# The low part of k for six jobs of batch 0: made by VectorE in place of POOL

### Which function is being tuned?

```python
def _attn_ref(q, k, v, s):                 # (4, 8, 576, 64), s (4, 8, 576)
    scores = scale * np.matmul(q, k.transpose(0, 1, 3, 2))
    cum = np.cumsum(np.maximum(s, 0.0), axis=-1)
    bias = -(cum[:, :, :, None] - cum[:, :, None, :])
    scores = np.where(causal, -1000000000.0, scores + np.minimum(bias, 0.0))
    scores = scores - np.max(scores, axis=-1, keepdims=True)
    attn = np.exp(scores)
    attn = attn / (np.sum(attn, axis=-1, keepdims=True) + 1e-09)
    return np.matmul(attn, v).astype(np.float32)

x = attention, as (2304, 512)
h = np.maximum(np.maximum(x @ w1, x @ w2), x @ w3)     # 768 wide
y = h @ w_out                                           # 512 wide
out = ((y @ w_a) * (y @ w_b)) @ w_out2                  # 1536 wide, then 512
```

### What does the change do?

`K_FIRST` is the first job whose low part of k is made by POOL. It goes from 2 to 8 (`LATER` is 2, `PARTIAL` is 8). All uses of it follow: POOL's `split_k` runs for jobs 8 to 31, VectorE's for jobs 0 to 7, the wait of the score matmuls and of the reload of `qk_raw` goes to the semaphore of the engine that makes the part, and POOL's `normalise` no longer waits for its own `split_k` in these slots. On VectorE, `split_k` stands in the slots of the first chunk behind the maximum of the up-matmuls and, for a job of three tiles, behind the reciprocal, and ahead of the low parts of the second and third transposed tile.

```diff
 QK_RING = 3
 
 LATER = FIRST[0] + 1
-K_FIRST = LATER
+K_FIRST = PARTIAL
```

### What did one profiled run look like?

How to read it: one execution, slowest core, us unless ns; L and a number is a source line. 1 busy time by engine, 2 the same in 40 slices (tenths; PEclk the granted TensorE clock), 3 DMA queues, 4 the chain that set the end, 5 groups by cost and what they waited for, 6 DMA issues and landing times.

```text
span 926.3 us, 16765 instructions
## 1 busy us (share of the span) xinstructions
PE 903.0 (97%) x5992; PEld 890.5 (96%) x5992; DVE 600.8 (65%) x1274; ACT 475.2 (51%) x1075; POOL 362.7 (39%) x464
## 2 busy tenths in 40 slices
PE   6799999999999999999999999999999999999998
PEld 5698999999999999999999999999999999999998
DVE  6788688766665666653334887885776774776750
ACT  4777777775755666543223544542544442444420
POOL 6799766655434454520012223231224231223200
PEclk9999999999999999999999999999999999999999
DMA  7553322231212212000032432221321121121101
GB/s 234 177 186 112 97 76 75 87 97 41 84 42 61 69 61 68 32 2 29 10 117 67 134 105 88 69 81 60 101 90 47 48 68 65 50 69 46 47 1 69
DMA packets 29329, 70.85 MB, mean 76 GB/s; under 512 B 3376, under 2 KB 14688, under 8 KB 29152
## 3 DMA queue, kind: packets, MB, share of 16 engines
q1 hardware_dynamic: 29248, 69.78, 23.7%
HBM read 59.88 MB, written 9.88 MB: 75 GB/s over the span
## 4 chain that ended last, share of the span: by engine, by line
PE 93%; DVE 3%; issue 2%; ACT 1%; DMA 1%; SPq 0%; ACTq 0%; DVEq 0%
PE bank L1664 27%; PE bank L1507 25%; PE bank L1671 16%; PE bank L1527 8%; PE bank L1458 6%; PE bank L1488 5%; PE bank L1474 5%; DMA f_qk<-in_front_qk 1%; DVE w_lo_even L1156 0%; DVE soft L1110 0%; PE bank L1558 0%; DVE w_lo L1091 0%; PE bank L1568 0%; DVE v_sb L1359 0%; DVE q_sb L1369 0%
## 5 line engine op out<-in xcount | busy, mean ns | idle before, releaser
L1507 PE MATMUL bank<-xs_hi,w_hi 128*128 128x256 f32 (+1 forms) x576 | 174.4, 303 | 1.0 <-ACT h_raw L781 0.7
L1507 PE MATMUL bank<-xs_hi,w_lo 128*128 128x256 f32 (+1 forms) x576 | 170.3, 296 | 0.0
L1507 PE MATMUL bank<-xs_lo,w_hi 128*128 128x256 f32 (+1 forms) x576 | 170.2, 296 | 0.0
L642 POOL TENSOR_SCALAR soft<-soft,rden 128x384 f32<-128x384 f32 (+4 forms) x144 | 90.9, 650 | 115.5 <-DVE rden L1097 111.2
L1507 PEld LDWEIGHTS bank<-xs_hi,w_hi 128*128 128x128 f32 x576 | 108.9, 189 | 2.1 <-issue 1.3
L1507 PEld LDWEIGHTS bank<-xs_lo,w_hi 128*128 128x128 f32 x576 | 109.1, 189 | 0.8
L1507 PEld LDWEIGHTS bank<-xs_hi,w_lo 128*128 128x128 f32 x576 | 109.0, 189 | 0.0
L1119 DVE TENSOR_TENSOR pt_lo<-bank,pt_hi 128x384 fp32r<-128x384 f32 (+4 forms) x144 | 71.1, 503 | 50.0 <-ACT pt_hi L749 48.6
L1110 DVE CUSTOM_DVE_ANT_0 soft<-bank,causal 128x384 f32<-128x384 f32 (+4 forms) x144 | 79.5, 560 | 35.6 <-PE bank L1458 34.7
L737 ACT ACTIVATE soft<-soft,neg_max 128x384 f32<-128x384 f32 (+4 forms) x144 | 88.6, 616 | 22.8 <-DVE neg_max L1110 21.7
L1671 PE MATMUL bank<-g_hi,wd_lo 128*128 128x384 f32 x288 | 96.2, 334 | 0.0
(11 more groups left out here) (148 smaller groups left out, 2263.9 us busy)
## 6 DMA issues: line engine op xcount, KB each, us to landing
qk_raw<-in_qk SPq DMA_DIRECT2D x32, 576.0 KB, 3.9
raw_even<-in_w SPq DMA_DIRECT2D x18, 512.0 KB, 3.8
raw_odd<-in_w SPq DMA_DIRECT2D x17, 512.0 KB, 3.6
w_raw<-in_w SPq DMA_DIRECT2D x16, 384.0 KB, 4.2
v_raw<-in_v SPq DMA_DIRECT2D x32, 160.0 KB, 2.2
y_raw<-y_dram SPq DMA_DIRECT2D x3, 1536.0 KB, 7.9
outT<-o_stage SPq DMA_DIRECT2D x24, 192.0 KB, 1.9
raw_even<-in_w SPq DMA_DIRECT2D x6, 256.0 KB, 3.6
```

Of the source, the lines that this page charges most:

```text
L642: nc.gpsimd.tensor_scalar(part, part, rden[n % 2][:, i:i + 1], 1.0, ALU.mult, ALU.mult).then_inc(prob_done, 1)
L1507: ins = nc.tensor.matmul(up_ps[g][:, 0:width1(c)], up1_w(w, f, g, kc), x[:, kc, 0:width1(c)], start=(kc == 0 and at == 0), stop=(kc == KC ...
```

### What were the times without the change?

| what | value |
| --- | --- |
| time, median of 3 | 927.6 us |
| the profiled execution: its own time; its span | 928.1 us; 926.3 us |
| busy over the span: PE, DVE, ACT, POOL | 903.0, 600.8, 475.2, 362.7 us |
| chain that ended last, by engine | PE 93%, DVE 3%, issue 2%, ACT 1%, DMA 1% |
| busy in 45 to 90 us (slots 2 to 6): PE, POOL, DVE, ACT | 42.4, 42.1, 37.8, 35.6 us |
| busy in 240 to 400 us: PE, POOL, DVE, ACT | 160.0, 71.0, 99.5, 97.6 us |
| DVE, low part of k of jobs 0 and 1 (64x576) | 0.75 us each |
| POOL, low part of k of jobs 2 to 13 (64x576) | 1.43 us each |

### What happened to the run time?

The edit hardly moved the run time (+0.19%).

The kernel with the change takes 928.9 us (median of 20 runs, 927.93 to 929.96), the kernel before 927.35 us in the same comparison. The ratio is 1.0019 with a 95% interval of 1.0012 to 1.0025: it became slower by 1.5 us. The forecast was 924.1 us.

What follows compares the result with a forecast made beforehand. TensorE was taken to bound the kernel, waiting 4.6 us for POOL's low part of k. Winning 2.6 us of that and 0.9 of a 0.98 us weight wait gave 3.5 us: forecast 924.1 us, range 922.2 to 926.8 us.

Steps and rivals of the forecast that it cites:

- What bounds the kernel there: Jobs 1 to 7: TensorE sets the pace, waiting only before the next job's first scores, six times, 4.6 us in all.
- The low part of k would come 0.25 us earlier in each slot: VectorE's 0.75 us subtraction behind the reciprocal readies k at about 53.4 us; TensorE starts some 0.25 us earlier than 53.86 us.
- the 2.6 us: The part of TensorE's 4.6 us of waits before the scores of jobs 2 to 7 that the forecast counted as won.
- VectorE has 8.3 us of work in a slot of 8.6 us, so only part of the wait comes back: VectorE gets 0.75 us more per slot, so its next maxima come later; 2.6 of 4.6 us of waits is won.
- A freed POOL only helps: POOL loses 1.43 us per slot: q's first low part shortens, the last weight piece comes earlier, winning 0.9 of 0.98 us.
- The strongest other side: VectorE's subtraction stretches to 1.2 us beside POOL's normalisation; scores and maxima come later, about 930 us; slower by over 0.2%: 0.08.
- Nothing behind it gives it back: After the changed stretch, nothing takes back the 3.5 us gain, since TensorE is full from 120 us on.

### Why was the prediction wrong?

**The main cause.** VectorE makes the low part of k in the wrong place of its queue: behind the reciprocal. That reciprocal waits for ScalarE's sum, and its end is what starts POOL's normalisation. A slot is read here from one reciprocal of VectorE to the next; it took 9.08 us before and 9.72 us after. With the subtraction behind the reciprocal two things went wrong. TensorE still waited for k. And POOL, which no longer makes k first, came to its share of the weight subtractions (in each slot VectorE makes two thirds of the low part of some weights of the dense block, as a pair of instructions, and POOL the rest) just when VectorE was at its pair; this collision stretched the pair from 1.56 to 2.16 us, on a loop of VectorE and ScalarE that then set the slot. Either one alone holds the slot up: with POOL's share held back until VectorE's pair was done the slot was 9.36 us, with TensorE waiting for k; with VectorE's subtraction cut to eight of 576 columns, which leaves most of the low part of k out, it was 9.19 us, with the collision; with both edits it was 8.82 us. The same subtraction moved in front of the maximum and the reciprocal, with nothing taken away, brought the slot to 8.78 us and the kernel to 925.7 us (ratio to before 0.9974, interval 0.9965 to 0.9984), where the change as made gave 928.9 us (ratio 1.0019, interval 1.0012 to 1.0025).

**What bounds the kernel there: right.** The prediction said that TensorE sets the pace and waits six times, 4.6 us in all, for POOL's part of k. With VectorE's subtraction cut to eight columns and POOL's share of the weights held behind VectorE's, the kernel took 924.3 us (ratio 0.9963), 3.2 us less by the medians. So the wait was on the path and worth most of what it showed.

**The low part of k would come 0.25 us earlier in each slot: wrong, and the step that failed first.** The prediction took VectorE's schedule of before, a reciprocal that ends at 52.63 us, and put 0.75 us behind it. (Six times 0.25 us is 1.5 us; from what the rest of the 2.6 us comes that it then counts as won, it does not say.) The 0.75 us was right (0.75 to 0.76 us in all eight jobs), but the reciprocal moved. In the trace after it sits behind 0.31 us of idle time, waiting for ScalarE's sum; in one slot the subtraction ran from 70.75 to 71.51 us and TensorE, ready at 71.02 us, started at 71.71 us. The 4.6 us of waits fell by 1.6 us, not by 2.6 us, and that nearly all in the first slot. TensorE got new waits as well: around that slot its weight loads waited 0.36 us in front of the third score tile and 0.36 us in front of the output.

**VectorE has 8.3 us of work in a slot of 8.6 us, so only part of the wait comes back: mis-sized.** The prediction let later maxima cost 2.0 of the 4.6 us and took a slot of 8.6 us; the slot became 9.72 us. A sum of busy time is not the length of a loop. In the slot after, VectorE also waits 0.77 us for ScalarE's transposed tile and 0.31 us for its sum, and its weight pair grew from 1.56 to 2.16 us; the chain that ended last goes from VectorE to ScalarE and back twice and does not touch TensorE. That the pair's length sets the slot is seen where POOL's share was moved into the next slot: POOL's copy of the next job came under the pair, it took 2.57 us, 0.41 us more, and the slot grew by 0.42 us.

**A freed POOL only helps: half right.** The low part of q did fall to 0.49 us in slots 2 to 6 (before 1.07 to 1.20 us in three of them), and TensorE's wait for the last weight piece fell from 0.98 to 0.4 us, 0.6 us of the 0.9 us forecast. But POOL reached its share of the weights just when VectorE was at its own. With POOL's share made to wait for VectorE's, the pair fell to 1.63 us, the slot to 9.36 us, and the time to 928.2 us (ratio 1.0006, interval 0.9997 to 1.0015): that the collision costs something is seen in the slot, but the times of the two kernels are not clearly apart, because TensorE's waits for k, 0.52 to 0.76 us per slot, were then the bound. Where k was cut to eight columns the same hold on POOL's share took the kernel from 926.7 to 924.3 us (ratios 0.9988 and 0.9963, intervals apart). It is not a matter of POOL alone either: with POOL's work as before and one unused subtraction more on VectorE in that place, the pair was at 2.16 us too, and the kernel took 932.1 us.

**Why the pair stretched.** In a kernel with one more, unused subtraction on VectorE, this subtraction of 64x576 started at 62.46 us, while a POOL subtraction ran from 61.60 to 63.03 us; it ended at 63.65 us, 0.62 us after POOL, and took 1.19 us, while POOL's took 1.43 us as always. The page "SBUF — State Buffer" of the Trainium skill, section "Who interferes with whom", says "A DVE instruction with two SBUF inputs contends with a GpSimd instruction that reads SBUF", calls the port pair that the two share an exclusive lock, and says that issue order decides who blocks. These rows agree with it. Not all do: in the kernel with the subtraction moved up, POOL's third scaling began at 63.77 us and VectorE's second weight subtraction at 64.26 us, and it was POOL that lost, with 1.71 us for a scaling of 0.74 us, while VectorE's took 0.68 us.

**The strongest other side: the right direction by the wrong road.** The prediction feared that VectorE's subtraction for k would be stretched to 1.2 us beside POOL's normalisation and named 930 us. The subtraction was never stretched; what stretched was the weight pair behind it. The measured loss is 1.5 us, 0.19%.

**Nothing behind it gives it back: right.** From the first down matmuls on (93.82 us before, 94.02 us after) the traces run alike: the last of that chunk begins at 107.73 and 107.94 us.

What stays open: moving the subtraction up did three things at once. It filled the 0.31 us of idle time, had k ready before TensorE, and kept POOL's share behind VectorE's pair. Holding POOL back alone gave 0.36 us per slot (9.72 to 9.36 us). The waits for k that TensorE still had then, 0.64 us per slot in the mean of slots 2 to 5, are about the other 0.58 us (9.36 to 8.78 us). The only run with k early and the collision kept, the one with eight columns at 9.19 us, leaves out VectorE's work as well, so how the parts divide in the kernel with the subtraction moved up is not shown.

### What carries over to other kernels?

Work that moves to another engine needs a place in its queue, and the place matters more than the length: here 0.76 us behind the reciprocal lost 1.5 us, and the same 0.76 us two places earlier gained 2.2 us. Try it in front of an instruction that waits for another engine, look at whom the instructions behind it release, and follow the loop through all engines, waits included, before busy time is taken as a bound. When an engine is freed, look at what its next instructions will now run beside; a wait that goes may only uncover a loop of the same length (9.19 us per slot here with the wait and VectorE's work both gone, 9.08 us before).

### What did the runs show of the hardware?

Subtractions and scalings of VectorE and POOL from SBUF took turns where they met. In the kernel with the change, instruction by instruction: POOL's last scaling ended at 63.56 us; then ended VectorE's first weight subtraction (begun at 63.08 us) at 64.10 us, POOL's first (begun at 63.53 us) at 64.69 us, VectorE's second at 65.24 us and POOL's second at 65.84 us. Each ended 0.54 to 0.60 us after the other engine's. It cost both sides: VectorE's pair took 2.16 us and POOL's 2.30 us, where they took 1.28 and 1.44 us with nothing of the other beside them, in the kernel with the eight columns and POOL's share held back.

Which engine began first made a difference. In the kernel with one more, unused subtraction on VectorE, this one began at 41.68 us and took 0.76 us, and POOL's subtraction, begun at 41.85 us, took 1.89 us; in a later slot POOL's began first, at 61.60 us, and took 1.43 us, and VectorE's, begun at 62.46 us, took 1.19 us. The turns are not strict, though. Beside POOL's three scalings, in the kernel with the subtraction moved up, VectorE's pair took 1.30 us and the scalings 2.94 us, where they took 1.99 to 2.01 us in that kernel with the eight columns.
